# The end of the program: which engines wait for the last scatters

**Profile.** One profiled execution on the slowest core, in us unless ns is written; L12 is line 12 of the kernel. 1 busy time (PEld: TensorE's weight loads), 2 busy tenths in 40 slices (PEclk: granted clock), 3 DMA queues, 4 the chain that ended last, 5 costly groups with the idle time before them and its releaser, 6 DMA issues.

```text
span 797.5 us, 11486 instructions
## 1 busy us (share of the span) xinstructions
PE 770.9 (97%) x4294; PEld 625.9 (78%) x4294; DVE 380.1 (48%) x716; ACT 321.5 (40%) x626; POOL 206.5 (26%) x275
## 2 busy tenths in 40 slices
PE   6999989999999999999999999999999999999993
PEld 4777657887878887878888887798898989897882
DVE  4777783553624235343245553545263454454421
ACT  4677874441334123351134542434242444343310
POOL 5468750000000300002300135151234322232320
PEclk9999999999999999999999999999999999999997
DMA  9878403510010000100323365347154464555320
GB/s 174 212 154 267 110 22 110 157 56 0 1 53 1 0 1 1 53 1 1 106 60 132 109 181 115 107 100 195 28 179 109 125 167 126 155 163 129 77 30 10
DMA packets 76378, 75.29 MB, mean 94 GB/s; under 512 B 46302, under 2 KB 53982, under 8 KB 76320
## 3 DMA queue, kind: packets, MB, share of 16 engines
q1 hardware_dynamic: 68560, 61.64, 26.9%
q0 software_dynamic: 7760, 12.89, 8.4%
HBM read 62.32 MB, written 13.75 MB: 95 GB/s over the span
## 4 chain that ended last, share of the span: by engine, by line
PE 89%; DVE 4%; issue 3%; ACT 2%; POOL 1%; DMA 1%; POOLq 0%; ACTq 0%
PE banks L512 25%; PE banks L543 13%; PE banks L1049 10%; PE banks L1070 10%; PE banks L1112 8%; PE banks L1078 4%; PE banks L1091 4%; PE banks L1682 3%; PE banks L1714 2%; PE banks L1694 2%; PE banks L1654 2%; DMA stage<-in_moe_w_dram 1%; PE banks L1678 1%; PE banks L1040 1%; PE banks L1026 1%
## 5 line engine op out<-in xcount | busy, mean ns | idle before, releaser
L512 PE MATMUL banks<-XN,W_mid 128*128 128x512 f32 x552 | 134.8, 397 | 0.0
L512 PEld LDWEIGHTS banks<-XN,W_mid 128*128 128x128 f32 x552 | 103.5, 188 | 25.7 <-issue 1.0
L403 POOL DMA_INDIRECT slots<-entry,slot_x x24 | 24.5, 1020 | 266.5 <-DVE slot_x L834 260.1
L1070 PE MATMUL banks<-W_mid,XN 128*128 128x512 f32 x240 | 72.6, 400 | 0.0
L512 PE MATMUL banks<-XN,W 128*128 128x512 f32 x288 | 70.5, 398 | 0.0
L512 PEld LDWEIGHTS banks<-XN,W 128*128 128x128 f32 x288 | 53.5, 188 | 14.4 <-issue 2.0
L649 ACT ACTIVATE HT<-act_b 128x512 fp32r<-128x512 f32 x36 | 22.8, 633 | 96.2 <-DVE act_b L755 88.1
L1599 POOL TENSOR_TENSOR prob<-prob,rinv 128x512 f32<-128x512 f32 (+1 forms) x48 | 48.8, 1016 | 41.9 <-DVE rinv L1882 41.8
L1112 PE MATMUL banks<-W_mid,XN 128*128 128x512 f32 x180 | 56.5, 405 | 0.0
L753 DVE TENSOR_TENSOR act_b<-act_b,banks 128x512 f32<-128x512 f32 x36 | 24.7, 686 | 64.7 <-ACT act_b L642 60.7
L933 POOL DMA_INDIRECT out_dram<-xT x16 | 27.5, 1717 | 105.7 <-DVE xT L1251 86.2
(11 more groups left out here) (230 smaller groups left out, 1435.8 us busy)
## 6 DMA issues: line engine op xcount, KB each, us to landing
stage<-in_moe_w_dram SPq DMA_DIRECT2D x64, 512.0 KB
rawv<-in_v_dram SPq DMA_DIRECT2D x16, 192.0 KB, 3.8
out_dram<-zrow SPq DMA_DIRECT2D x1, 3072.0 KB, 12.7
moe_rows<-xT SPq DMA_DIRECT2D x12, 256.0 KB, 2.5
rawq<-in_q_dram SPq DMA_DIRECT2D x14, 192.0 KB, 3.6
rawk<-in_k_dram SPq DMA_DIRECT2D x14, 192.0 KB, 4.3
stage<-in_moe_w_gate_dram SPq DMA_DIRECT2D x4, 512.0 KB
stage<-in_moe_w_val_dram SPq DMA_DIRECT2D x4, 512.0 KB
```

Of the source, the lines that this page charges most:

```text
L512: last = nc.tensor.matmul(bank[2 * kind + n % 2][:], up_weight(kind, hw, k, c), xn[:, hx, k, :], start=(m == 0 and k == 0), stop=(m == 2 a ...
L1070: last = nc.tensor.matmul(bank[5 + t][:], he_pair[:, k, hh, t * P:(t + 1) * P], w2_part(e, hw, k), start=(q == 1), stop=(q == 24))
```

**Old kernel.**

| | before |
|---|---|
| median of 3 runs | 798.52 us |
| profiled execution, its own time | 799.29 us |
| its span (first to last instruction) | 797.5 us |
| TensorE matmul | 770.9 us busy, 97% |
| VectorE | 380.1 us busy, 48% |
| ScalarE | 321.5 us busy, 40% |
| POOL | 206.5 us busy, 26% |
| DMA moved | 75.29 MB |

**Reference program.**

```python
noisy_logits = x @ w_gate + log1p(exp(x @ w_noise)) * noise      # 1536 tokens x 8 experts
top2 = np.argpartition(-noisy_logits, 2, axis=1)[:, :2]          # two experts per token
top2_w = softmax of the two logits
out = np.zeros((N, D))
for e in range(8):
    for k in range(2):
        mask = top2[:, k] == e
        h = np.maximum(x[mask] @ w1[e], 0.0)                     # 512 -> 1024
        out[mask] += top2_w[mask, k, None] * (h @ w2[e])         # 1024 -> 512
```

**Modification.** POOL's three waits and its `settle` at the end are taken out. VectorE waits in its place for the last single scatter and then clears `short`. SyncE waits in its place for the pair scatters 14 and 15. POOL goes from the issue of the last scatter to the end of the block.

```diff
@@ sp_moe @@
+            for i in (2 * E - 2, 2 * E - 1):
+                sp.wait_ge(sems["scT%d" % (i % 3)], 16 * (i // 3 + 1))
@@ pool_experts @@
                 scatter_pair(2 * e)
                 scatter_pair(2 * e + 1)
                 loop_one(e, n, before)
-            pool.wait_ge(sems["sc1"], (before + n) * 16)
-            settle(5)
-            pair_added(2 * E - 2)
-            pair_added(2 * E - 1)
@@ dve_experts @@
                 pair_out(2 * e + 1)
                 loop_one(e, n, before)
+            dve.wait_ge(sems["sc1"], (before + n) * 16)
+            nc.vector.memset(short, 0.0)
```

**Forecast.** The end was taken as one POOL chain: last scatter's issue, landing, addition, DRAIN, barrier. DRAIN's end at 794.1 plus 0.23 us of barrier gave span 794.3, 3.2 us off; 798.52 - 3.2 = 795.3 us, range 794.8 to 798.6.

**Outcome.** Change in run time: -0.31%.

| | before | after |
|---|---|---|
| median | 798.2 us (7 runs) | 795.38 us (7 runs) |
| ratio to before | | 0.9969, 95% interval 0.9957 to 0.998 |
| profiled execution, own time | 799.29 us | 795.03 us |
| its span | 797.5 us | 793.3 us |

The kernel became about 2.5 us faster (798.2 x 0.0031; the interval is 1.6 to 3.4 us): under 2%, but clear of the noise. The two spans differ by 4.2 us, which is more; 1.6 us of that came before the edit, as VectorE's last row product starts at 784.38 in the one and at 782.82 in the other.

The account below looks back on a forecast made before the run.

Parts of the forecast that it names:

- The chain at the end: After the last matmul, on POOL: last scatter's issue, its landing, the addition, 6.18 us of DRAIN, 0.2 us of barrier.
- 6.18 us from the moment the engine is idle: POOL's final DRAIN: starts its work at the last issue's end, 787.91, and ends 6.18 us later at 794.1.
- It is work of fixed size as far as this profile can tell: Reason given for POOL's final DRAIN: its 6.18 us isn't waiting for a transfer, as the queue was already empty.
- Rival A: POOL's final DRAIN waits for the landing, then takes its 6.18 us; gain 0.2 us, 798.3 us; chance 0.20.
- Rival B: POOL's final DRAIN walks the queue over 16 engines, staying at unfinished ones; gain 0.5 to 2.0 us; chance 0.13.
- Rival C: POOL's sequencer does the DRAIN's work beside the last scatter's issue, 786.3 to 792.5; gain 4.8 us; chance 0.06.
- Rival D: POOL's final DRAIN finds the transfer under way and repeats its whole pass, ending at 800.3; 3.0 us slower; chance 0.07.

Follow-up runs that it names:

- e2: The changed kernel with POOL's wait for the last single scatter put back, without the small addition: ratio 1.0004 to the kernel before.
- e1: Control: the changed kernel with asserted bounds on the two counts each engine loads per expert: ratio 0.9966 to the kernel before.
- e7: The changed kernel, counts bounded, with one early POOL DRAIN in the loop of expert 4 (22 DMAs left for the end): 791.93 us, one run.
- e8: The changed kernel, counts bounded, with one early POOL DRAIN in the loop of expert 6 (6 DMAs left for the end): 792.8 us, one run.
- e5: The changed kernel, counts bounded, with one early POOL DRAIN in expert 7's loop, ahead of the last scatter: 792.16 us, ratio 0.9919.
- e6: As e5, but with the early DRAIN in every round of the loops of experts 2 to 7: 791.15 us, ratio 0.9915.
- e3: The kernel before with 40 small chained POOL memsets between the last landing and the end of its program: 805.84 us, one run.
- e4: The kernel before with four more POOL DRAINs, three after entry scatters and one just ahead of the barrier's own: 798.33 us, one run.
- e9: The kernel before, counts bounded, with the one early POOL DRAIN of e5 in expert 7's loop: 792.88 us, ratio 0.9938.

**Why the prediction was right, point by point.**

*The chain at the end* was read rightly. Without POOL's wait the DRAIN gets part of its work done beside the transfer, and everything else is early: VectorE's report at 789.5 is ahead of POOL's by 3.5 us (2.4 to 3.0 had been worked out), its memset took 0.06 us (a 128x8 one had 65 ns), SyncE was there at 776.8 (777.9 had been the bound). e2 shows that this one wait is the whole gain.

*The size*: 3.2 us predicted, 2.7 us in the traces, 2.5 us in the medians. The forecast of 795.3 us lies nearer to the measured 795.38 than that, since the median of before, with four runs more, came out at 798.2 and not 798.52. The term that was mis-sized is "6.18 us from the moment the engine is idle": the DRAIN's end was 6.69 us behind the issue's end, and 6.53 in e1.

*The way to that size* was wrong, though the number is near. The prediction let the DRAIN's work run through from the issue's end, whatever the transfer does, and called itself wrong if the DRAIN's end stayed tied to the landing. It is tied to it, with a shorter tail: 3.63 us behind the memset's start in the kernel after and in e1, and 0.041 us for each DMA in e7, e8, e5 and e6. Before the change all of the DRAIN's 6.18 us stood behind the landing; after it 3.63 us did. That is 2.55 us hidden beside the transfer, and the remaining 0.2 us are the addition and the branch that stood on POOL ahead of the DRAIN. That 3.0 us of transfer and 3.6 us behind it add up to nearly the 6.18 us of the forecast is luck. Whether the part behind the landing is a second pass over the same DMAs, which the near-equal halves of the early DRAINs would fit, no run tests.

*The reason given for the size* failed in one half. "It is work of fixed size as far as this profile can tell": work, yes (e3), and not fixed (e4, e5, e9). The profile had the hint, 186 ns before the first DMA against 6184 ns at the end, and the text used it for rivals A and B alone.

*Rival A* has its premise right and its sum wrong. A DRAIN waits for the transfer in flight (e5: 3.2 us with one DMA to pay for, against 0.14 in e9, where it had landed), but it doesn't keep all of its other work until then: 3.63 us of it came behind the landing, not 6.18. *Rival B*, a walk held at its first engine, put the DRAIN's end at 795.3 or later, 7.4 us and more behind the issue's end of 787.91; 6.7 was measured. The time behind the landing goes with the number of DMAs (0.03, 0.23, 0.89, 3.63 us), not with 15 or 16 steps of a fixed length. *Rival C*: the DRAIN does stand at 784.7 in the sequencer, but ends 8.4 us later, not 6.2; its work isn't done beside the issue. *Rival D*, a second pass of the full 6.18 us, would have been a DRAIN of 14 us.

The page "VectorE: DVE Perf Modes" of the Trainium skill, section "The DRAIN you can't avoid", with its 12 ns for the DRAINs around a kernel, comes near only where POOL had issued nothing since the last one (34 and 53 ns in e4), and is off by a factor of hundreds at the end of the kernel before. The Trainium skill speaks there of the DRAINs that the runtime puts ahead of and behind a program; those on L65 are the program's own barrier, so the prediction was comparing two things that may not be the same.

**What to carry to other kernels.**

Look behind the last busy instruction: here 6.2 of the last 6.4 us of a tuned kernel were a single DRAIN of POOL that no busy share counts. The engine that issues indirect DMAs should meet the end of the program with few of them behind its last DRAIN; an explicit DRAIN in a place where it waits anyway, here 7.8 us for VectorE, takes the cost off the end, for less risk if it is done often (e6). Such a DRAIN also waits for a gather just issued, so its place must be one where POOL has that time. Moving the final wait to another engine hides only the part of the DRAIN that runs beside the last transfer, 2.5 of 6.2 us here, and is worth 0.1 us once the backlog is gone.

**What the runs showed of the hardware.**

- A DRAIN on POOL pays for the DMAs that POOL has issued since its last DRAIN, though they had landed before: 0.03 us for none, 0.7 us for 8, 6.2 us for 73, 7.5 us for 88 (the last of them a gather in flight that lands 0.9 us into the DRAIN); 6.2 us of small work in between doesn't shorten it (e3).
- The price isn't one law for all counts: 0.085 to 0.09 us for each of 8 to 88 DMAs, but 6.16 to 6.18 us for 89 and 7.17 for 113 at the end of programs without an earlier DRAIN. The cause is open.
- A DRAIN on POOL also waits for the landing of a transfer in flight, and 0.041 us of its work for each DMA comes behind that landing (1, 6, 22 and 89 DMAs; e5 to e8, e1 and the kernel after).
